# A weight product two chunks earlier, stores without a wait for the last loads, and three more keep-busy matmuls

### What is the reference?

```python
x = attention(q, k, v, mem_k, mem_v)          # 3072 tokens x 512, windows of 32 + 16 + 8 + 8
h = x @ w_in                                  # 512 -> 2048
x = (h * sigmoid(h)) @ w_out                  # 2048 -> 512
logits = x @ phi                              # 512 -> 32 slots
d = softmax(logits, over tokens)
slot_input = d.T @ x
for e in range(8):
    slot_out[e] = relu(slot_input[e] @ w1[e]) @ w2[e]   # 512 -> 1024 -> 512
out = softmax(logits, over slots) @ slot_out
```

### What was edited?

The product and its transpose move from chunks 11 and 12 to chunks 9 and 10 of block 0, on TensorE and on VectorE. SyncE's wait for the last but one unit ahead of the stores goes. In the tail the two calls of `keep_busy` around the last `slot_outputs` grow from 2 and 2 to 3 and 4.

```diff
--- before.py
+++ after.py
@@ pe_block
-                if b == 0 and k == 11:
+                if b == 0 and k == 9:
                     pe_w2(pe)
                 if b and at_pause and scores_at(b, n) is not None:
                     pe_scores(pe, scores_at(b, n), b if k > DISPATCH_STEP else 0)
-                if b == 0 and k == 12:
+                if b == 0 and k == 10:
                     pe_w2_T(pe)
@@ block.sync
             for u in range(EARLY, len(places)):
                 load_unit(u)
-
-            sp.wait_ge(unit_in[NU - 2], 16)
             for r in range(NR):
@@ block.tensor
-            keep_busy(2, s_ps)
+            keep_busy(3, s_ps)
             slot_outputs(pe, 2)
-            keep_busy(2, s_ps)
+            keep_busy(4, s_ps)
             outputs(pe, 5)
             outputs(pe, 6)
```

### Where does the old version spend its time?

The page is one execution under the profiler, slowest core; times in us unless marked ns, Lnnn a source line. Parts: engine busy times, 40 slices in busy tenths (PEclk is TensorE's granted clock), DMA queues, the critical chain, the costliest instruction groups (busy, mean ns, idle before and its releaser), DMA issues.

```text
span 465.9 us, 12613 instructions
## 1 busy us (share of the span) xinstructions
PE 448.0 (96%) x5610; PEld 334.3 (72%) x5610; DVE 277.2 (59%) x544; ACT 139.4 (30%) x259; POOL 47.4 (10%) x44
## 2 busy tenths in 40 slices
PE   6899999999999999999999999999999999999983
PEld 5798877777776787768777677787677878543662
DVE  4677658666587556766666676559544656641242
ACT  2666323233332233322233323233122222311031
POOL 2775000000000000000000000000000000000000
PEclk9999999999999999999999999999999999999998
DMA  8998231332142133302332132120250579999996
GB/s 285 411 414 342 82 126 47 104 103 86 33 178 99 62 136 103 103 7 98 104 103 64 40 103 96 47 99 1 69 205 1 214 286 424 397 421 420 420 399 276
DMA packets 14965, 81.61 MB, mean 175 GB/s; under 512 B 1600, under 2 KB 1728, under 8 KB 9152
## 3 DMA queue, kind: packets, MB, share of 16 engines
q1 hardware_dynamic: 14912, 80.81, 45.5%
HBM read 74.51 MB, written 6.29 MB: 173 GB/s over the span
## 4 chain that ended last, share of the span: by engine, by line
PE 91%; DMA 3%; DVE 3%; issue 1%; ACT 0%; DVEq 0%
PE h_ps L323 58%; PE o_ps L307 5%; PE lpu_ps L340 5%; PE sx_ps L282 4%; PE lpu_ps L373 4%; DMA qk_sb<-qk 3%; PE lpu_ps L715 2%; PE sx_ps L373 2%; PE pt_ps L293 2%; PE h_ps L1031 2%; DVE unit L963 1%; PE h_ps L750 1%; PE o_ps L1011 1%; PE pt_ps L1031 1%; PE lpu_ps L383 1%
## 5 line engine op out<-in xcount | busy, mean ns | idle before, releaser
L323 PE MATMUL h_ps<-x_odd,w_pair 128*128 128x512 f32 x576 | 138.3, 394 | 0.0
L323 PEld LDWEIGHTS h_ps<-x_odd,w_pair 128*128 128x128 f32 x576 | 106.3, 188 | 27.8 <-issue 4.6
L558 DVE SCALAR_TENSOR_TENSOR gT<-gT,h_ps 128x512 f32<-128x512 f32 (+1 forms) x108 | 66.1, 612 | 92.2 <-ACT gT L440 92.0
L440 ACT ACTIVATE gT<-h_ps 128x512 f32<-128x512 f32 (+1 forms) x108 | 58.5, 541 | 177.1 <-PE h_ps L323 176.4
L323 PE MATMUL h_ps<-x_even,w_pair 128*128 128x512 f32 x384 | 92.5, 395 | 0.0
L323 PEld LDWEIGHTS h_ps<-x_even,w_pair 128*128 128x128 f32 x384 | 70.9, 188 | 16.8 <-issue 1.7
L568 DVE STREAM_TRANSPOSE gB<-gT 128x512 f32<-128x512 f32 x80 | 56.7, 709 | 1.8
L323 PE MATMUL h_ps<-x_short,w_pair 128*128 128x256 f32 x384 | 51.4, 288 | 0.9 <-DVE gT L558 0.5
L323 PEld LDWEIGHTS h_ps<-x_short,w_pair 128*128 128x128 f32 x384 | 47.4, 191 | 6.0 <-issue 2.9
L542 POOL TENSOR_TENSOR sc<-sc,row_stats 128x512 f32<-128x512 f32 x23 | 24.0, 1044 | 272.5 <-DVE row_stats L536 272.5
L460 ACT ACTIVATE sc<-sc 128x512 f32<-128x512 f32 x23 | 14.6, 633 | 53.2 <-DVE sc L525 49.1
(11 more groups left out here) (193 smaller groups left out, 391.4 us busy)
## 6 DMA issues: line engine op xcount, KB each, us to landing
unit<-w SPq DMA_DIRECT2D x31, 1024.0 KB, 9.7
qk_sb<-qk SPq DMA_DIRECT2D x24, 640.0 KB, 5.3
v_sb<-v SPq DMA_DIRECT2D x24, 512.0 KB, 3.6
out<-unit SPq DMA_DIRECT2D x5, 1024.0 KB, 6.9
w_stage<-w_in SPq DMA_DIRECT2D x4, 1024.0 KB, 11.0
wot<-w_outT SPq DMA_DIRECT2D x4, 1024.0 KB, 13.5
unit<-w_out SPq DMA_DIRECT2D x4, 1024.0 KB, 5.3
unit_acc<-w SPq DMA_DIRECT2D x1, 1024.0 KB, 9.2
```

Of the source, the lines that this page charges most:

```text
L323: last = nc.tensor.matmul(h_ps[k % 2][:, 0:TOKS[b]], w_pair[:, k // 2, w, kc, k % 2 * 128:k % 2 * 128 + 128], x[:, lo, kc, 0:TOKS[b]], sta ...
L440: nc.scalar.activation(gt_of(b, k), h_ps[k % 2][:, 0:TOKS[b]], ACT.Tanh, scale=0.5).then_inc(tanh_done, 1)
L558: nc.vector.scalar_tensor_tensor(out=gt_of(b, k), in0=gt_of(b, k), scalar=1.0, in1=h_ps[k % 2][:, 0:TOKS[b]], op0=ALU.add, op1=ALU.mult).t ...
```

### How fast was the old version?

| | |
|---|---|
| median of 3 runs | 467.47 us (467.39 to 467.88) |
| profiled execution | 467.88 us, its span 465.9 us |
| PE busy | 448.0 us (96%) |
| PEld busy | 334.3 us (72%) |
| DVE busy | 277.2 us (59%) |
| ACT busy | 139.4 us (30%) |
| DMA traffic | 81.61 MB, mean 175 GB/s |
| chain that ended last | PE 91%, DMA 3%, DVE 3%, issue 1% |

### Faster or slower?

Change in run time: +0.63%.

The changed kernel took 470.60 us (median of 5 runs, 470.07 to 471.04) against 467.47 us. The ratio is 1.0063 with a 95% interval of 1.0044 to 1.0084: slower, by 0.6%. Its profiled execution took 471.48 us with a span of 469.5 us, 3.6 us more than the span of before.

A forecast was written before the change was run, and what follows sets the result against it. The prediction took TensorE as back to back, with almost no idle time where the product moves. Its terms, +0.1 - 0.4 + 0.5 = +0.2 us, gave 467.7 us, range 465.7 to 469.2.

The forecast's parts named there:

- the landing of the last tile: Block 0, weight product: last `wot` tile lands between 40.2 and 42.7 us, near the low end; wait 0 to 0.5, taken +0.1 us.
- the move gains nothing and can only cost: Block 0, TensorE: moving the product two chunks earlier removes no matmul, only puts 3.6 us of work ahead of other work.
- the price of the keep-busy matmuls: Tail, last chain: one more keep-busy matmul adds about 0.2 us, two more about 0.35 us net; taken as +0.5 us.
- nothing comes back from the keep-busy matmuls: Tail: the granted clock is already full there, so the added matmuls return no time against their +0.5 us.
- the gain from the earlier stores: Tail: first output store starts 3.5 us earlier, counting only if TensorE's 2.09 us idle time in second FFN shortens; -0.4 us.

### Why was the prediction wrong?

**The main cause.** The forecast was 467.7 us, 0.2 us more than before, in a range of 465.7 to 469.2; measured were 470.6 us. The kernel is slower because the weight product, moved two chunks ahead in block 0, stands before the last of its four tiles has landed. The tile landed at 43.01 us, TensorE reached the product at 39.04 us, and the product took 7.56 us instead of 3.57 us. Four kernels show it. With this move alone the kernel took 471.7 us against 468.5 us (ratio 1.0075, 1.0050 to 1.0101). With the same move, but the product computed from the first tile and waiting only for that, it took 468.8 us against 468.5 (1.0023, 0.9997 to 1.0049). With the move and all four tiles, but the last two issued ahead of 1.2 MB of attention inputs, it took 467.8 us against 467.75 (1.0004, 0.9981 to 1.0026). With the product one chunk earlier instead of two, where it is reached at 43.03 us, it took 467.0 us against 468.5 (0.9979, 0.9956 to 1.0002).

**The step that failed: the landing of the last tile.** The prediction saw this wait as the risk of the move and gave the landing as 40.2 to 42.7 us (issue at 28.0 us plus 12.2 to 14.7 us). Then it took the low end, "with DMA full until then", and put 0 to 0.5 us, in the sum 0.1 us. Full traffic was no reason for the low end, and the low end was another tile's: in the trace of before, the third tile took 12.2 us to land and the last one, issued at 28.0 us, 14.3 us, as the issue of each by itself shows. That puts the landing at 42.3 us and the wait at 2.4 us, and with the other terms as they were the forecast would have been 467.47 + 2.4 - 0.4 + 0.5 = 470.0 us, beside the 470.6 measured. That it comes so close is in part chance: the last tile took 15.69 us in the profiled execution of the changed kernel and 14.16 us with the move alone, and the product took 3.99 and 2.19 us longer than before, so the wait moves by almost 2 us between executions. The term was in the sum, and its size was off: 0.1 us, where 2.2 to 4.0 us were measured.

**Why the tile lands so late.** Bytes over the full rate give too early a landing, because the last bytes do not move at the full rate. With the transfers behind the tile held back, traffic fell from 434 to 205 GB/s at 39 us and to 33 GB/s at 42 us, and the tile landed only at 43.24 us. The four windows from 39 to 43 us moved 0.47 MB in all; at 434 GB/s that would be 1.1 us (an estimate), and it took 4.2. The Trainium skill, "DMA: Bandwidth & Descriptors", section "Why a DMA increments its semaphore by 16 and not by 1", says that a transfer is spread over up to 16 engines which finish independently, and that only the full count means that all data has landed. This trace fits that: 4.2 us lie between the fall of the mean traffic and the landing. Which engine was last, and why, no view here shows.

**Right: the move gains nothing and can only cost.** TensorE was back to back there. Beside the wait, the order itself cost 0.41 us in block 0, seen in the kernel whose product waits for one tile only; the prediction had nothing for it. About half of it, 0.20 us, is a wait of TensorE where VectorE copies the transposed product ahead of the sums of attention. The new order has this copy in the chunk in which scores and values also come due; the old one had it in a chunk without them. Another 0.17 us stands between the transposes and the product, for a reason not shown.

**Right: the price of the keep-busy matmuls.** Three more calls of matmuls whose results nobody reads were forecast at +0.5 us (0.2 and 0.35) and measured at 0.66 us: from the last 17 matmuls of the second expert layer to the first output matmul it is 2.68 us in the changed kernel, 2.69 us with the tail's changes alone, and 2.02 us before.

**Not settled: that nothing comes back from the keep-busy matmuls.** The prediction said so because the granted clock is already full there. In the profiled execution of before it is 1.00 there. It is not so in every execution. With the transfers behind the last tile held back, in a kernel whose tail is that of before, TensorE was idle for 1.99 us ahead of the last 17 matmuls, the granted clock then fell to 0.50 (1.2 GHz) from 460 to 463 us, and from these matmuls to the first output matmul it took 3.41 us instead of 2.02. The kernel before was idle for 2.09 us at the same place and kept 1.00. Over all other executions with the tail of before the mean clock was 0.993 or less in 29 of 80, and with the new tail in 1 of 16. The new tail may thus save some executions about 2 us. This is not shown: no other execution with a mean clock that low has a trace, and the one that has shows a second fall, to 0.89 between 5 and 20 us, with which the tail has nothing to do.

**Not shown: the gain from the earlier stores.** The prediction took -0.4 us, through a shorter idle time in the last part of the second expert layer. That idle time was 2.09 us before and 1.44 us after, but it was 0.54 us in a kernel whose tail is that of before and 0.31 us in one with the new tail. It varies between executions by more than the term. With both changes of the tail together and the product in its old place the kernel took 467.3 us against 468.5 (0.9982, 0.9961 to 1.0004), but more of its executions had a high mean clock; among those with 0.996 or more it took 467.25 us against 466.9, so no gain is shown. The two changes of the tail were not run apart, and what the idle time waits for, the last weight tile or instructions, stays open.

**How the wait absorbs other time.** In the changed kernel, with the move alone, and with the transfers behind held back, the product was reached at 39.04, 39.89 and 41.35 us, and the last tile landed at 43.01, 42.06 and 43.24 us. Each time the next hidden-layer matmul started 3.59 us after the landing, whenever the product had been reached. Once an engine waits for a transfer, time gained ahead of the wait is lost in it, unless the transfer also starts sooner.

### What carries over to other kernels?

Before moving work ahead to an engine that is never idle, look up when its inputs land, and read the time from issue to landing for the very load that is waited for, not the shortest of a group and not bytes over the mean rate. A slack of 2.5 us (here the product at 44.8 us against a landing at 42.3 us) is spent by a move of 5 us, and such a move must gain something to be worth it. If the place is wanted, move the load as well: with two loads ahead of 1.2 MB of others no loss was left that the times resolve (467.8 us against 467.75), and 1.05 us in block 0.

### What did the runs show of the hardware?

- With nothing behind it in the queue, the last of several 1 MB tiles landed 4.2 us after the mean traffic had fallen by half. With 1.2 MB issued behind it its time from issue to landing was no different (14.10 us without, 14.16 us with, one execution each). In six kernels with the same loads behind it, it was 13.9 to 15.7 us.
- TensorE's idle time of "issue" in the last part of the second expert layer, at the same matmul each time, was 2.09, 1.99, 1.86, 1.58, 1.16 and 0.54 us in six executions with the same code of the tail. One profiled execution is not enough to credit a change with such a difference.
- In block 0 the granted clock played no part: it was 1.00 of 2.4 GHz before and after, also in the windows in which TensorE waited for the tile. Over whole executions the time went with it: the same kernel took 466.9 us at a mean of 0.996 or more and 469.1 us below it, 2.2 us apart (15 executions each), which is more than the 0.66 us of the keep-busy matmuls.
